# Routing operands of the later phases moved from SBUF to PSUM, and the steps behind the take one block later

**Profile.** One profiled execution on the slowest core, in us unless ns is written; L12 is line 12 of the kernel. 1 busy time (PEld: TensorE's weight loads), 2 busy tenths in 40 slices (PEclk: granted clock), 3 DMA queues, 4 the chain that ended last, 5 costly groups with the idle time before them and its releaser, 6 DMA issues.

```text
span 863.3 us, 16838 instructions
## 1 busy us (share of the span) xinstructions
PE 824.6 (96%) x6115; PEld 785.4 (91%) x6115; DVE 536.3 (62%) x1127; ACT 299.0 (35%) x605; POOL 247.4 (29%) x263
## 2 busy tenths in 40 slices
PE   9999992995999999999999999999999999999995
PEld 5888982795999999999999999999999999999995
DVE  9999977748745674567456645764576457642332
ACT  2566652330333333333333333333233332333221
POOL 3222210385824041404140514050405040504001
PEclk9999995897999999999999999999999999999998
DMA  8898843301210121022102210220022002200000
GB/s 288 287 318 285 299 149 96 125 1 51 77 49 28 54 85 36 26 65 80 37 18 70 78 34 18 73 82 28 18 73 82 27 18 73 82 27 19 1 1 32
DMA packets 25858, 70.98 MB, mean 82 GB/s; under 512 B 3808, under 2 KB 10464, under 8 KB 25824
## 3 DMA queue, kind: packets, MB, share of 16 engines
q1 hardware_dynamic: 19296, 56.39, 19.9%
q0 software_dynamic: 3072, 9.44, 3.4%
q10 hardware_dynamic: 3456, 4.72, 1.5%
HBM read 61.10 MB, written 9.44 MB: 82 GB/s over the span
## 4 chain that ended last, share of the span: by engine, by line
PE 77%; DVE 4%; issue 1%; ACT 1%; DMA 0%; POOL 0%; POOLq 0%; ACTq 0%; DVEq 0%
PE ps_up L1702 47%; PE ps_acc L1702 28%; DVE quick_free_cap L927 1%; PE ps_turn_again L959 1%; PE ps_turn_again L979 1%; PE ps_turn L1708 1%; DVE z_low L1658 1%; ACT z_high L1600 0%; DVE quick_at_row L896 0%; PE ps_turn_again L815 0%; DMA x_tok<-x_rows,slot_token 0%; DVE quick_at_row L784 0%; PE ps_up L1708 0%; POOL x_tok L1561 0%; DVE ps_up L1667 0%
## 5 line engine op out<-in xcount | busy, mean ns | idle before, releaser
L1506 POOL TENSOR_TENSOR w_low<-w_raw,w_high 128x384 fp32r<-128x384 f32 x120 | 127.7, 1090 | 247.1 <-ACT w_high L1587 246.8
L1702 PE MATMUL ps_up<-z_high,gated_high 128*128 128x384 f32 x576 | 197.0, 342 | 1.4 <-DVE z_low L1658 1.4
L1702 PE MATMUL ps_up<-z_low,gated_high 128*128 128x384 f32 x576 | 194.9, 338 | 0.0
L1702 PE MATMUL ps_up<-z_high,gated_low 128*128 128x384 f32 x576 | 194.2, 337 | 0.0
L1606 ACT CAST u_high<-ps_up 128x384 fp32r<-128x384 f32 x96 | 46.0, 479 | 203.8 <-DVE ps_up L1667 203.8
L1702 PEld LDWEIGHTS ps_up<-z_high,gated_high 128*128 128x128 f32 x576 | 108.7, 189 | 3.0 <-issue 2.0
L1702 PEld LDWEIGHTS ps_up<-z_high,gated_low 128*128 128x128 f32 x576 | 108.3, 188 | 0.0
L1702 PEld LDWEIGHTS ps_up<-z_low,gated_high 128*128 128x128 f32 x576 | 108.2, 188 | 0.0
L1702 PE MATMUL ps_acc<-gated_high,u_high 128*128 128x384 f32 x288 | 98.8, 343 | 9.0 <-DVE u_low L1670 9.0
L1663 DVE TENSOR_TENSOR act_out<-ps_up,act_out 128x384 f32<-128x384 f32 x96 | 53.4, 557 | 80.8 <-ACT act_out L1603 72.7
L1702 PE MATMUL ps_acc<-gated_high,u_low 128*128 128x384 f32 x288 | 98.0, 340 | 0.0
(11 more groups left out here) (196 smaller groups left out, 1452.9 us busy)
## 6 DMA issues: line engine op xcount, KB each, us to landing
w_raw<-in_experts SPq DMA_DIRECT2D x64, 384.0 KB, 3.1
qka_in<-in_qka SPq DMA_DIRECT2D x22, 770.5 KB, 6.0
gated_raw<-in_gated SPq DMA_DIRECT2D x12, 576.0 KB, 6.0
v_in<-in_v SPq DMA_DIRECT2D x24, 192.0 KB, 5.1
x_rows<-y_rows ACTq DMA_DIRECT2D x24, 192.0 KB, 3.7
qka_in<-in_qka SPq DMA_DIRECT2D x2, 512.0 KB, 4.8
qka_in<-in_qka SPq DMA_DIRECT2D x2, 258.5 KB, 3.6
out<-o_tok,to_rows POOLq DMA_INDIRECT x24
```

Source lines behind the costliest of these rows:

```text
L1506: part = pool.tensor_tensor(w.low[:, m % RING, cols], w.raw[:, m % RING, cols], w.high[:, m % RING, cols].bitcast(F32), ALU.subtract)
L1702: mm = pe.matmul(acc, lhs[a], rhs[b], start=(first and i == 0), stop=(last and i == 2))
```

**Old kernel.**

| what | value |
|---|---|
| time, median of 3 | 866.2 us (866.18 to 866.59) |
| time of the profiled execution | 865.13 us |
| span of the profiled execution | 863.3 us |
| TensorE busy | 824.6 us (96%) |
| VectorE busy | 536.3 us (62%) |
| ScalarE busy | 299.0 us (35%) |
| GpSimd busy | 247.4 us (29%) |
| mean granted TensorE clock | 0.976 |
| chain that ended last | TensorE 77%, VectorE 4%, issue 1%, ScalarE 1% |

**Reference program.**

```python
def _attn_ref(q, k, v, alpha):                       # B, H, S, D = 4, 8, 768, 48
    for t in range(S):
        state = alpha[:, :, t, :, None] * state + np.einsum('bhd,bhe->bhde', k[:, :, t], v[:, :, t])
        y[:, :, t] = np.einsum('bhd,bhde->bhe', q[:, :, t], state)

def _moe_ref(x, w_gate, w1, w2):                     # N, D, E, F = 3072, 384, 8, 1024
    cap = N // E
    logits = x @ w_gate
    for idx in np.argsort(-logits.flatten()):        # greedy: best (token, expert) pair first
        tok, e = int(idx) // E, int(idx) % E
        if assigned[tok] >= 0 or counts[e] >= cap:
            continue
        assigned[tok] = e
        counts[e] += 1
    for e in range(E):
        out[assigned == e] = np.maximum(x[assigned == e] @ w1[e], 0.0) @ w2[e]

def _moe2_ref(x, w_gate, w_val, w_out):              # d_ff = 1536
    g = x @ w_gate
    return (g / (1.0 + np.exp(-g)) * (x @ w_val)) @ w_out
```

**Modification.** In phases 1 to 7 the small operands that VectorE's routing instructions read (`best`, `is_over`, `got`, `room_now`, `newly_full`, `rank`, `past_next`, `at_col`, `row`, `open_cap`, `fine_step`, a copy of `low`) lie in the bank of PSUM that the routing already uses, so that no elementwise instruction reads all its tensors from SBUF. Phase 0 keeps its operands in SBUF. The caps and the assignment are computed ahead of the sums of `got`; the product for `room` and all steps behind it (room, ranks, listing, choice) move one block later. Some copies go away (`full_now`, `high`, `is_over`, `best_of`), `past` is computed in two halves, and two copies are made once (`keep_apart`).

```diff
-QUICK_LINKS = 53
+QUICK_LINKS = 48
+Operands = namedtuple("Operands", "best is_over got room_now newly_full rank past past_next at_col cols_past row")
...
-    STEPS_A_PHASE = TAKE + 7
+    STEPS_A_PHASE = TAKE + 8
...
     def use(self, bank):
...
-        spare = bank[:, 512 - P:512]
-        self.free, self.place_of, self.best_of, self.number = (spare[:, n * TILES:(n + 1) * TILES] for n in range(4))
...
+        self.free, self.place_of, self.number = (words(TILES) for _ in range(3))
+        self.slot_best, self.slot_number = (words(SLOTS) for _ in range(2))
+        self.open_cap, room_now, newly_full = (words(E) for _ in range(3))
+        self.fine_step = words(FINE_ROUNDS)
+        shared = words(TILES * E)
+        got = shared.rearrange("p (t e) -> p t e", t=TILES)
+        past_next, at_col = (shared[:, n * TILES * T3:(n + 1) * TILES * T3].rearrange("p (t c) -> p t c", t=TILES)
+                             for n in range(2))
+        assert at[0] > CAP
+        best, self.low_apart, self.expert_numbers = (words(count) for count in (TILES, 1, E))
+        self.later = Operands(best, self.free, got, room_now, newly_full, self.free, self.first.past, past_next, at_col,
+                              self.first.cols_past, self.number)
...
+    def operands(self, p):
+        return self.first if isinstance(p, int) else self.later
...
     def vector_step(self, dve, p, s):
...
-            link(dve.tensor_copy(self.expert_numbers, self.numbers[:, 1:E + 1]))
-            link(dve.tensor_copy(self.best_of, self.best[:]))
...
         if s == take:
-            self.take(dve, self.is_over_apart)
-        if s == take + 1:
+            self.take(dve, p)
+        if s == take + 2:
             dve.wait_ge(self.got_summed, p + 1)
-            link(dve.tensor_tensor(self.room[:], self.room[:], self.ps_room, ALU.subtract))
-            link(dve.tensor_scalar(self.full_now[:], self.room[:], 0.5, None, ALU.is_lt))
-            link(dve.tensor_tensor(self.newly_full[:], self.full_now[:], self.full_before[:], ALU.subtract))
...
+            link(dve.tensor_tensor(o.room_now[:, :], self.room[:], self.ps_room, ALU.subtract))
+            link(dve.scalar_tensor_tensor(out=o.newly_full[:, :], in0=o.room_now[:, :], scalar=0.5,
+                                          in1=self.full_before[:], op0=ALU.is_lt, op1=ALU.subtract))
...
-        if s == take + 2:
+        if s == take + 3:
             dve.wait_ge(self.mine_ranked, p + 1)
...
-        if s in (take + 3, take + 4):
+        if s in (take + 4, take + 5):
...
-        if s == take + 5:
+        if s == take + 6:
             dve.wait_ge(self.tokens_ready, p + 1)
...
-        if s == take + 6:
+        if s == take + 7:
             self.choose(dve)
...
+    def take(self, dve, p):
+        link = lambda ins: self.link(dve, ins)
+        o = self.operands(p)
+        te = [P, TILES, E]
+        link(dve.tensor_scalar(o.is_over[:, :], o.best[:, :], self.base[:, 0:1], None, ALU.is_ge))
+        link(dve.tensor_tensor(o.got[:, :, :], self.choice[:], o.is_over[:, :].unsqueeze(2).broadcast_to(te), ALU.mult))
+        if o is self.later:
+            self.assign(dve, o)
+        with self.nc.allow_low_precision(reason="counts up to TILES are exact"):
+            dve.tensor_reduce(self.got_rows[:], o.got[:, :, :].rearrange("p t e -> p e t"), AX_X,
+                              ALU.add).then_inc(self.got_ready, 1)
+        if o is self.first:
+            self.assign(dve, o)
+
+    def assign(self, dve, o):
+        self.link(dve, dve.scalar_tensor_tensor(out=self.free_cap[:], in0=o.is_over[:, :], scalar=-2.0 * BIG,
+                                                in1=self.free_cap[:], op0=ALU.mult, op1=ALU.add))
+        self.link(dve, dve.tensor_tensor(self.assigned[:], self.assigned[:], o.got[:, :, :], ALU.add))
...
     def choose(self, dve):
-        link(dve.tensor_reduce(self.best[:], self.limited[:], AX_X, ALU.max))
-        link(dve.tensor_tensor(self.best[:], self.best[:], self.free_cap[:], ALU.min))
+        best = self.later.best
+        link(dve.tensor_reduce(best, self.limited[:], AX_X, ALU.max))
+        link(dve.tensor_tensor(best, best, self.free_cap[:], ALU.min))
...
     def tensor_step(self, pe, p, s):
-        if s == take:
+        if s == take + 1:
             pe.wait_ge(self.got_ready, p + 1)
...
-        if s == take + 1:
+        if s == take + 2:
             pe.wait_ge(self.mine_ready, p + 1)
...
-        if s == take + 4:
+        if s == take + 5:
             for i in range(2):
-                pe.wait_ge(self.at_row_ready, 2 * p + i + 1)
+                pe.wait_ge(self.at_row_ready, 2 * p + (i + 1 if self.operands(p) is self.first else 2))
```

More of the change, by code:

```diff
@@ L596, in __init__ @@
         self.room_or_big = sb("room_or_big", [P, E])
-        self.open_cap = sb("open_cap", [P, E])
         self.free_cap = sb("free_cap", [P, TILES])
@@ L608, in __init__ @@
         self.fine_scale = sb("fine_scale", [P, FINE_ROUNDS])
-        self.fine_step = sb("fine_step", [P, FINE_ROUNDS])
         self.fine_cuts = sb("fine_cuts", [P, FINE_ROUNDS, FINE_CUTS - 1])
@@ L622, in __init__ @@
         self.cut_full = sb("cut_full", [FINE_CUTS - 1, 1], BF16)
-        self.is_over = sb("is_over", [P, TILES])
-        self.got = sb("got", te, BF16)
+        is_over = sb("is_over", [P, TILES])
+        got = sb("got", te, BF16)
         self.got_rows = sb("got_rows", [P, E], BF16)
         self.assigned = sb("assigned", te, BF16)
-        self.full_now = sb("full_now", [P, E])
+        room_now = sb("room_now", [P, E])
         self.full_before = sb("full_before", [P, E])
-        self.newly_full = sb("newly_full", [P, E])
+        newly_full = sb("newly_full", [P, E])
         self.filled = sb("filled", [P, PHASES + 1])
-        self.expert = sb("expert", [P, 1])
         self.expert_part = sb("expert_part", [P, E])
@@ L635, in __init__ @@
         self.before = sb("before", [P, TILES])
[L636 to L640, removed]
+        rank = sb("rank", [P, TILES])
+        past = sb("past", [P, TILES, 2 * T3])
+        at_col = sb("at_col", [P, TILES, T3])
+        cols_past = sb("cols_past", [P, TILES])
+        row = sb("row", [P, TILES], BF16)
         self.token_parts = sb("token_parts", [P, TILES, T3, 2], BF16)
         self.still_free = sb("still_free", [P, TILES], BF16)
+        self.first = Operands(self.best, is_over, got, room_now, newly_full, rank, past[:, :, 0:T3], past[:, :, T3:2 * T3], at_col,
+                              cols_past, row)
         self.odd = sb("odd", [P, 3])
@@ L681 @@
     CONSTS = 5
-    SET = 13 + FINE_ROUNDS
+    SET = 12 + FINE_ROUNDS
     def use(self, bank):
@@ L691, in use, with words @@
         self.bank = bank
-        spare = bank[:, 512 - P:512]
-        self.free, self.place_of, self.best_of, self.number = (spare[:, n * TILES:(n + 1) * TILES] for n in range(4))
[L696 to L699, removed]
+        at = [96]
+        def words(count):
+            at[0] += count
+            return bank[:, at[0] - count:at[0]]
+        self.free, self.place_of, self.number = (words(TILES) for _ in range(3))
[10 more added lines that the diff above has]
+                              self.first.cols_past, self.number)
     def load(self, sp, consts):
@@ L708, in set_up @@
         for ap, value in ((self.ones, 1.0), (self.ones2, 1.0), (self.assigned, 0.0), (self.free_cap, BIG),
-                          (self.open_cap, BIG), (self.room, float(CAP)), (self.room_or_big, float(CAP)),
+                          (self.room, float(CAP)), (self.room_or_big, float(CAP)),
                           (self.full_before, 0.0), (self.zeros, 0.0), (self.filled, 0.0), (self.odd, 0.0)):
@@ L829, in vector_step @@
         if s == 0:
-            link(dve.tensor_scalar(self.free, self.best[:], -0.1 * BIG, None, ALU.is_gt))
+            link(dve.tensor_scalar(self.free, o.best, -0.1 * BIG, None, ALU.is_gt))
             link(dve.tensor_tensor_scan(self.place, self.free, self.zeros[:], 0.0, ALU.add, ALU.add))
             link(dve.tensor_tensor(self.place_of, self.place, self.free, ALU.mult))
-            link(dve.tensor_copy(self.expert_numbers, self.numbers[:, 1:E + 1]))
-            link(dve.tensor_copy(self.best_of, self.best[:]))
             link(dve.tensor_tensor(self.held, self.place_of.unsqueeze(1).broadcast_to(by_slot),
@@ L841, in vector_step @@
         if s == 1:
-            for of, into in ((self.best_of, self.slot_best), (self.number, self.slot_number)):
+            for of, into in ((o.best, self.slot_best), (self.number, self.slot_number)):
                 link(dve.tensor_tensor(self.held_part, self.held, of.unsqueeze(1).broadcast_to(by_slot), ALU.mult))
@@ L854, in vector_step @@
         if s == take:
-            self.take(dve, self.is_over_apart)
-        if s == take + 1:
+            self.take(dve, p)
+        if s == take + 2:
             dve.wait_ge(self.got_summed, p + 1)
```

(81 more changed lines are left out.)

**Effect.** The edit saved 1.3% of the run time.

| kernel | median us | range | ratio to before, 95% interval |
|---|---|---|---|
| before | 866.19 | 865.51 to 866.59 (4 runs) | |
| after | 854.35 | 853.85 to 856.20 (4 runs) | 0.9868 (0.9851 to 0.9885) |

The kernel became 11.8 us faster. The profiled execution took 853.85 us, with a span of 852.0 us against 863.3 and a mean granted clock of 0.983 against 0.976. TensorE is busy for 822.0 us (before 824.6), VectorE for 508.2 us (before 536.3).

The account below looks back on a forecast made before the run. The prediction took the experts to be bound by TensorE. From 866.2 us it subtracted the 10.6 us lost in expert 0, all else counting nothing or cancelling, for 855.6 us, between 854.2 and 857.8, with chance 0.93 of faster.

Parts of the forecast that it names:

- The size, 10.6 us: Expert 0: the block takes 96.24 us to expert 1, against 85.67 from expert 1 to 2; removing the hold returns 10.6 us.
- 8.7 us of waiting: Expert 0: TensorE waits 8.69 us for the `u_low` queued behind `free_cap`.
- about 1.9 us of slow matmuls: Expert 0: the rest of the loss, about 1.9 us, is TensorE's lower clock after its wait.
- its danger: Another VectorE instruction in GpSimd's run is held in place of `free_cap`: stays at 866 us; chance within 0.2%: 0.04.
- a later list would not delay the gather: Listing one block, about 4.8 us, later costs nothing: GpSimd reaches the gather at 319.35 us, when the list should be there.
- The feared 870 us: Weight loads or gather pushed behind their use in seven loops, 2 us each: about 870 us; chance of slower 0.03.
- Worth nothing in experts 1 to 6: Fewer copies and shorter VectorE instructions in experts 1 to 6 bring nothing, since TensorE is full there.
- Held until GpSimd pauses: Routing in phases 1 to 7: with an operand in PSUM, no elementwise instruction should be held until GpSimd pauses.

**Why the prediction was right, and what it missed.**

The prediction was 855.6 us, between 854.2 and 857.8; measured were 854.35 us, after 866.19 before, a ratio of 0.9868 (0.9851 to 0.9885). That is 1.2 us less than forecast and 0.15 us above the lower end of the range.

**Main cause of the outcome.** In expert 0 one VectorE instruction of 24 elements a partition (`free_cap`), whose two tensors both lay in SBUF, was held for 10.14 us behind an unbroken run of GpSimd's splits (the 128x384 subtractions that make `gated_low`), and TensorE waited 8.69 us for the `u_low` queued behind it. The change gives that instruction and its neighbours an operand in PSUM. `free_cap` takes 0.18 us, TensorE does not wait, and the time from a block of expert 0 to the same block of expert 1 falls from 96.24 to 85.57 us, by 10.67 us. Putting that one operand back into SBUF in the changed kernel brought the hold (10.72 us), the wait (8.75 us) and the time (865.36 us) back.

**The size, 10.6 us.** It was read as what expert 0 took more than expert 1, 10.57 us; 10.67 us came back there. It was divided into 8.7 us of waiting, which is what the row showed, and about 1.9 us of slow matmuls, which was only what was left over. The rows show most of that: from 208.18 to 211.32 us the kernel before ran at a granted clock of 0.50 and took 3.14 us for what takes 1.61 us at 1.00 after the change, 1.5 us more, and the start of the next block was 0.2 us slower. The last 0.2 us were not traced to a row.

**Why all operands had to move.** The prediction named as its danger that another instruction in the run would be held instead. That is what happened when only the one operand was moved in the kernel before: `free_cap` took 0.18 us, the next instruction with both tensors in SBUF (`assigned`) took 10.06 us, and the kernel 865.98 us. The changed kernel leaves none.

**The block shift costs nothing and brings nothing.** The prediction held that a later list would not delay the gather. In expert 1 of the changed kernel the list was there 1.4 us before GpSimd reached it, and the gathered rows 5.5 us before TensorE used them; in expert 0 GpSimd waited 0.32 us for the list, and TensorE did not wait for the tokens. With the shift undone and the PSUM operands kept the kernel took 855.37 us, with it 854.35 us; the ranges of the two overlap, and the time from a block of expert 0 to the same block of expert 1 was 85.57 us in both. The feared 870 us, by loads or gathers that come too late, had no part in it.

**"Worth nothing in experts 1 to 6" was slightly off.** VectorE's busy time in one pass of the loop fell from 50.8 to 48.2 us: some copies are gone, and four routing instructions that had taken 0.57 to 1.11 us beside shorter GpSimd work took 0.17 to 0.35 us. GpSimd gained too: its 16 `w_low` instructions of the pass took 15.8 us instead of 17.1 us. For TensorE the pass from expert 1 to 2 went from 85.67 to 85.57 us, and from expert 1 to expert 7 the time between equal blocks fell from 513.17 to 512.70 us. That is 0.5 us, the larger part of the 0.6 us by which the span fell beyond expert 0 (11.3 us in all). The kernels with PSUM operands take 85.56 to 85.60 us from expert 1 to 2, those with SBUF operands 85.64 to 85.67 us; what makes that tenth of a microsecond was not tried. The other 0.5 us of the 11.8 lie inside the spread between executions.

**"Held until GpSimd pauses" was too simple.** It gave the right end of the hold, but not its cause. Two runs of the kernel before with all operands left in SBUF show it. With GpSimd made to wait for TensorE between blocks, `free_cap` was held for 0.96 us, until the next split, although GpSimd went on; that kernel took 864.47 us, as late tokens and holds of about 1 us each kept TensorE waiting. With a semaphore between each split and the next and nothing else changed, `free_cap` took 0.58 us, and the kernel 857.44 us. So VectorE lost ten turns in a row only in the long unbroken run of splits. And the run ended when it did because of the stall itself: the run's 27 splits (178.77 to 204.9 us, of which the prediction read the last 20) are nine blocks, and the tenth waits for a value product that TensorE could not reach while it waited for `u_low`; GpSimd then stood idle for 10.1 us. Unheld, GpSimd runs on for 30 splits, to 207.92 us.

By the Trainium skill, "SBUF — State Buffer", section "Who interferes with whom", a VectorE instruction with two SBUF inputs contends with a GpSimd instruction that reads SBUF, and one with at most one SBUF input, outside the two-port modes, does not; the traces agree, with 10.14 us for `free_cap` from SBUF and 0.18 us with one operand in PSUM. Its summary says that the second to issue "fully blocks until the first finishes". That holds for the splits kept apart (0.58 us). For the unbroken run the measurement decides: the hold went past ten ends of splits.

**Open.** What ends a hold was not isolated: a semaphore wait both spaces the splits (1.11 us instead of 0.97 us apiece) and keeps the next from being queued. A gap is not needed. With GpSimd made to wait between blocks, three splits took 2.97 us with nothing between them, and three VectorE instructions inside that burst were held for 0.99, 0.91 and 0.92 us, one split each. In the kernel before, GpSimd also ran back to back from 224.83 to 232.66 us, on work that waited for other engines, and there VectorE's holds ended with single GpSimd instructions too:

```profile
226.79 1.04 DVE L906 COPY quick_full_before<-quick_full_now 128x8 f32<-128x8 f32 x1
228.15 0.65 DVE L908 TENSOR_SCALAR quick_open_cap<-quick_room 128x8 f32<-128x8 f32 x1
228.83 0.93 DVE L910 SCALAR_TENSOR_TENSOR quick_room_or_big<-quick_open_cap,quick_room 128x8 f32<-128x8 f32 x1
...
224.83 2.97 POOL L1364 TENSOR_TENSOR gated_low<-gated_raw,gated_high 128x384 fp32r<-128x384 f32 x3
227.74 2.00 POOL L1506 TENSOR_TENSOR w_low<-w_raw,w_high 128x384 fp32r<-128x384 f32 x2
```

That speaks for how much GpSimd has queued and ready rather than for the spacing, but no run varies the queue alone.

**What to carry to other kernels.**

A tiny instruction that takes fifty times as long as its like (10.14 against 0.18 us) is a hold, not work: look at what the other engine was doing until the microsecond in which it ended. The gain is what TensorE waited plus what it ran slowly afterwards, best read as the difference between two equal stretches with and without the hold. Move every operand that can be caught, or none, since the hold passes to the next instruction; and try a semaphore between the instructions of the long run first, as it brought back 9 of 12 us alone, and all of them with `free_cap` as the only instruction left with both tensors in SBUF.

**What was not expected of the hardware.**

A wait of GpSimd on its own semaphore, which costs it 0.14 us a split, shortened VectorE's hold from 10.14 to 0.58 us. Without it the hold lasted ten splits of 0.97 us, for two operations and two types alike: 10.72 us for a `scalar_tensor_tensor` in fp32, 10.06 us for a `tensor_tensor` in bf16. A copy of one element a partition from SBUF to SBUF (0.14 us) was not held just ahead of it, in the same run.
